# First similarities without the products of zeros between them, and the last output tile copied and stored in two halves

## What was changed

The four calls of `similarities` keep their products; the first three pass no tile for the products of zeros, so nine of twelve are gone. The last output tile is copied in two halves of 256 columns with a semaphore each, and stored by two DMAs.

```diff
--- before.py
+++ after.py
@@ -253,6 +253,7 @@
         y_wide_ready = sem("y_wide_ready")
         y_rest_ready = sem("y_rest_ready")
         y_ready = sem("y_ready")
+        y_last_ready = sem("y_last_ready")
         stored = sem("stored")
 
         inv_dram = nc.dram_tensor("inv_dram", (S,), f32, kind="Internal").ap()
@@ -477,7 +478,12 @@
             def store(e):
                 for m in range(NT):
                     sp.wait_ge(y_ready, NT * (e - 2) + m + 1)
-                    sp.dma_start(out_v[NT * (e - 2) + m], y_out[:, m]).then_inc(stored, 16)
+                    if e == 3 and m == NT - 1:
+                        sp.dma_start(out_v[NT * (e - 2) + m][:, 0:N // 2], y_out[:, m, 0:N // 2]).then_inc(stored, 16)
+                        sp.wait_ge(y_last_ready, 1)
+                        sp.dma_start(out_v[NT * (e - 2) + m][:, N // 2:N], y_out[:, m, N // 2:N]).then_inc(stored, 16)
+                    else:
+                        sp.dma_start(out_v[NT * (e - 2) + m], y_out[:, m]).then_inc(stored, 16)
 
             for k in range(LAST_STEP):
                 if k + 2 < LAST_STEP:
@@ -491,7 +497,7 @@
                 if k == 3 * STEPS:
                     store(2)
             store(3)
-            sp.wait_ge(stored, 16 * 2 * NT)
+            sp.wait_ge(stored, 16 * (2 * NT + 1))
 
         @block.gpsimd
         def _(pool):
@@ -944,7 +950,11 @@
                     act.wait_ge(second_done, FT * (e + 1))
                 if e == 3:
                     act.wait_ge(stored, 16 * NT)
-                act.activation(y_out[:, m], acc[m], ACT.Copy, scale=1.0 / 6.0).then_inc(y_ready, 1)
+                if e == 3 and m == NT - 1:
+                    act.activation(y_out[:, m, 0:N // 2], acc[m][:, 0:N // 2], ACT.Copy, scale=1.0 / 6.0).then_inc(y_ready, 1)
+                    act.activation(y_out[:, m, N // 2:N], acc[m][:, N // 2:N], ACT.Copy, scale=1.0 / 6.0).then_inc(y_last_ready, 1)
+                else:
+                    act.activation(y_out[:, m], acc[m], ACT.Copy, scale=1.0 / 6.0).then_inc(y_ready, 1)
 
             o_copy(NH - 1, 0)
             for k in range(LAST_STEP):
@@ -1229,7 +1239,8 @@
                                      cent_f[:, n % H].rearrange("p r c -> p (r c)"), start=True, stop=True)
                     if j == HALF_TILES - 1:
                         last.then_inc(sims, 1)
-                    pe.matmul(between, warm[:, :], warm[:, :].unsqueeze(1).to_broadcast([P, 2, P]), start=True, stop=True)
+                    if between is not None:
+                        pe.matmul(between, warm[:, :], warm[:, :].unsqueeze(1).to_broadcast([P, 2, P]), start=True, stop=True)
 
             def similarities_third(n, k):
 
@@ -1425,15 +1436,15 @@
 
             keep_busy(6)
             pe.wait_ge(cent_copied, 3)
-            similarities(0, 0, o_ps[:, 0:2 * P])
-            similarities(0, 1, o_ps[:, 0:2 * P])
+            similarities(0, 0, None)
+            similarities(0, 1, None)
             keep_busy(6)
             pe.wait_ge(tops_ready, 2)
             for r in range(2):
                 for j in range(NT):
                     last = pe.transpose(pt_ps[2 - r][0:CLUSTERS, :].bitcast(bf16)[:, j * P:(j + 1) * P], tops[:, r, j], ident_bf[:, :])
             last.then_inc(tops_tr, 1)
-            similarities(1, 0, o_ps[:, 0:2 * P])
+            similarities(1, 0, None)
             pe.wait_ge(consts, N_CONSTS)
             pe.wait_ge(tops_copied, 1)
             pe.wait_ge(first_copied, 1)
```

## What the kernel has to compute

```python
# q, k, v: (2, 8, 768, 64); centroids: (8, 16, 64)
q_assign = argmax(q_n @ c_n.T)          # 16 clusters for each head
k_assign = argmax(k_n @ c_n.T)
scores = where(q_assign == k_assign, (q @ k.T) / 8, -1e9)
x = softmax(scores) @ v                 # -> 1536 tokens x 512
h = x @ w_in1;  x = (relu(h) + log1p(exp(-abs(h)))) @ w_out1   # d_ff 2048
h = x @ w_in2;  y = (h * clip(h + 3, 0, 6) / 6) @ w_out2       # 1536 x 512
```

## The kernel as it stood

| what | us |
|---|---|
| median of 3 runs | 753.22 (752.69 to 753.83) |
| profiled execution, its own time | 753.38 |
| profiled execution, span from first to last instruction | 751.7 |
| TensorE busy (share of the span) | 741.6 (99%) |
| VectorE / ScalarE / GpSimd busy | 527.9 / 519.9 / 548.6 |
| share of TensorE in the chain that ended last | 97% |
| mean granted TensorE clock | 0.995 of full speed |
| first transposes of `tops` on TensorE begin at | 8.30 |
| first scores complete, row maximum begins on VectorE at | 12.81 |
| last output copy on ScalarE | 748.63, for 0.60 |
| six output stores issued by SyncE | 745.86 to 749.6, each landing 2.0 after its issue |

### Profiler output for the unedited kernel

The page is one execution under the profiler, slowest core; times in us unless marked ns, Lnnn a source line. Parts: engine busy times, 40 slices in busy tenths (PEclk is TensorE's granted clock), DMA queues, the critical chain, the costliest instruction groups (busy, mean ns, idle before and its releaser), DMA issues.

```text
span 751.7 us, 13200 instructions
## 1 busy us (share of the span) xinstructions
PE 741.6 (99%) x4374; PEld 680.2 (90%) x4374; DVE 527.9 (70%) x790; ACT 519.9 (69%) x1061; POOL 548.6 (73%) x492
## 2 busy tenths in 40 slices
PE   9999999999999799999999999999999999999998
PEld 7899999999989799999999999999898988989886
DVE  6988888888887668685567867665777654555542
ACT  5788888888887777878797787764655546454443
POOL 6446659879849889797768989767997777765640
PEclk9999999999999899999999999999999999999999
DMA  7578677778761411222111312132121314112102
GB/s 207 132 173 192 158 174 192 159 176 197 175 169 23 130 57 57 73 84 66 62 57 56 99 57 72 57 88 68 56 71 57 99 57 146 65 57 88 39 29 85
DMA packets 43475, 76.19 MB, mean 101 GB/s; under 512 B 8560, under 2 KB 14928, under 8 KB 43408
## 3 DMA queue, kind: packets, MB, share of 16 engines
q1 hardware_dynamic: 43264, 75.05, 36.8%
q10 hardware_dynamic: 144, 0.30, 0.1%
HBM read 47.64 MB, written 4.67 MB: 70 GB/s over the span
## 4 chain that ended last, share of the span: by engine, by line
PE 97%; DVE 1%; ACT 1%; issue 0%; POOL 0%; ACTq 0%; DVEq 0%; POOLq 0%
PE s_ps L1349 10%; PE s_ps L1351 10%; PE s_ps L1350 10%; PE o_ps L1318 9%; PE pt_ps L1298 9%; PE s_ps L1284 5%; PE s_ps L1286 4%; PE pt_ps L1405 3%; PE pt_ps L1406 3%; PE pt_ps L1404 3%; PE s_ps L1241 2%; PE s_ps L1371 2%; PE s_ps L1406 2%; PE s_ps L1372 2%; PE s_ps L1405 2%; PE pt_ps L1371 2%
## 5 line engine op out<-in xcount | busy, mean ns | idle before, releaser
L646 POOL TENSOR_TENSOR a_lo<-w_in_raw,a_hi 128x512 fp32r<-128x512 f32 x96 | 124.0, 1304 | 68.4 <-ACT a_hi L909 67.9
L1349 PE MATMUL s_ps<-b_hi,a_hi 128*128 128x384 f32 x448 | 151.7, 339 | 4.2 <-ACT x L817 4.2
L1351 PE MATMUL s_ps<-b_hi,a_lo 128*128 128x384 f32 x448 | 151.4, 338 | 0.0
L1350 PE MATMUL s_ps<-b_lo,a_hi 128*128 128x384 f32 x448 | 151.1, 337 | 0.0
L1161 DVE TENSOR_TENSOR hid_lo<-hid,hid_hi 128x384 fp32r<-128x384 f32 x128 | 119.5, 953 | 1.7 <-ACT hid_hi L895 1.0
L652 POOL TENSOR_TENSOR w_out_lo<-w_out_raw,w_out_hi 128x512 fp32r<-128x512 f32 x64 | 91.0, 1421 | 39.8 <-ACT w_out_hi L918 39.7
L1065 DVE TENSOR_TENSOR p_lo<-pt_ps,p_hi 128x512 fp32r<-128x512 f32 x144 | 99.0, 687 | 22.3 <-ACT p_hi L800 19.6
L800 ACT ACTIVATE p_hi<-pt_ps 128x512 fp32r<-128x512 f32 x144 | 86.0, 597 | 30.0 <-PE pt_ps L1298 30.0
L1059 DVE TENSOR_REDUCE neg_max<-s_ps 128x1 f32<-128x768 f32 x96 | 91.1, 948 | 0.7
L1349 PEld LDWEIGHTS s_ps<-b_hi,a_hi 128*128 128x128 f32 x448 | 84.9, 190 | 7.1 <-issue 4.5
L791 ACT ACTIVATE probs<-s_ps,neg_max 128x768 f32<-128x768 f32 x96 | 86.3, 899 | 2.2 <-DVE neg_max L1059 1.4
(11 more groups left out here) (191 smaller groups left out, 1844.9 us busy)
## 6 DMA issues: line engine op xcount, KB each, us to landing
w_in_raw<-in_w_in SPq DMA_DIRECT2D x64, 256.0 KB, 3.4
w_out_raw<-in_w_out SPq DMA_DIRECT2D x64, 256.0 KB, 2.7
qk_raw<-in_qk SPq DMA_DIRECT2D x16, 384.0 KB, 3.5
v_raw<-in_v SPq DMA_DIRECT2D x16, 192.0 KB, 3.9
kb<-qk_lo SPq DMA_DIRECT2D x16, 192.0 KB, 2.9
inv_all<-inv_dram SPq DMA_DIRECT2D x16, 192.0 KB, 3.7
o_low<-o_sb SPq DMA_DIRECT2D x16, 192.0 KB, 2.9
out_y<-y_out SPq DMA_DIRECT2D x12, 256.0 KB, 2.7
```

Of the source, the lines that this page charges most:

```text
L646: pool.tensor_tensor(lo[:, 2 * part:2 * part + 2], raw[:, part % 2], hi[:, 2 * part:2 * part + 2].bitcast(f32), ALU.subtract).then_inc(a_r ...
L1349: pe.matmul(dst, a_h[:, a, d], b_h[:, b, d], start=opens and d == 0, stop=False, skip_group_check=True)
L1350: pe.matmul(dst, a_h[:, a, d], b_l[:, b, d], start=False, stop=False, skip_group_check=True)
L1351: last = pe.matmul(dst, a_l[:, a, d], b_h[:, b, d], start=False, stop=d == 1, skip_group_check=True)
```

## On the chip

About level: a run takes 0.26% more time than it did.

| | before | after |
|---|---|---|
| median of 22 runs, us | 753.20 (752.49 to 754.17) | 754.60 (753.10 to 757.85) |
| ratio of the times | 1 | 1.0026 (95% interval 1.0016 to 1.0036) |
| profiled execution / span, us | 753.38 / 751.7 | 755.88 / 754.2 |
| mean granted TensorE clock of that execution | 0.995 | 0.991 |

The kernel became slower by 0.26%, and the median hides how. The 22 times of after lie on three levels with nothing between them: 11 at 753.1 to 753.9, 4 at 755.3 to 755.9, 7 at 757.5 to 757.9. Those of before are all under 754.2. The means are 753.18 and 755.21. Of the 2.0 us between them the top level brings 1.42 (7/22 of 4.47), the middle one 0.43 (4/22 of 2.35) and the lowest 0.19. The profiled execution is one of the middle level.

The account below looks back on a forecast made before the run. TensorE, busy for 99% of the span, was taken as the bound. About 0.2 us gained at the start, nothing for pair 1 and zero at the tail, off 753.22, gave 753.0 us, range 752.0 to 754.3 (8 in 10).

Parts of the forecast that it names:

- A gain of 0.2 us up to the first row maximum: Kernel start: everything up to the first row maximum moves earlier by about 0.2 us, and TensorE keeps that afterwards.
- The way to a slower kernel: Between 6 and 10 us, fewer columns drop TensorE to its lower clock, about 756 us; slower by over 0.2%: 0.15.
- The start itself, 0.2 us of gain: Pair 0, before the first maxima: six products without zeros are some 0.4 us shorter, but maxima turn only 0.2 earlier.
- a product without its product of zeros at 0.185 us: Similarities at the start: weight loads still pass, so a product costs about 0.185 us instead of 0.25 a pair.
- The 0.21 us that VectorE had waited: Second half of pair 0: VectorE waited only 0.21 us for it, so the gain is 0.2 us and no more.
- The three products of zeros of pair 1, nothing: Pair 1 at the start: they precede products waiting for ScalarE's copy of those transposes, so removing them counts nothing.
- The tail, zero: Last tile's stores: first half 0.25 us earlier, second 0.1 later, DMA engines full; zero, within 0.3 either way.

## Afterwards

### Why the prediction was wrong

The prediction was 753.0 us with a range of 752.0 to 754.3 and 15% for a slower kernel. Measured were 754.6 us against 753.2, slower by 0.26% (0.16 to 0.36). Main cause: the nine products of zeros had kept TensorE's clock up at the start of the kernel. Without them it falls at 8 or 12 us from 2.4 to 1.2 GHz, or rises late, and in half of the executions that costs 2 us or more. With those nine gone and the tail untouched the kernel took 754.04 us with 5 of 11 executions over 755, as the full change has 11 of 22; with only the tail changed it took 753.41 against 753.16, and none was over 755.

- **A gain of 0.2 us up to the first row maximum, "and TensorE should keep that for the rest".** This is the step that failed. It took the durations of before as given and asked only where the removed work lay on the chain. But the removed work held the clock. In the trace of after TensorE ran at 0.50 of full speed from 8.0 to 18.3 us, which put the first transposes of the probabilities 3.2 us back and, after a gain of 0.66 us at the long wait near 250 us, the end of the span 2.5 us.
- **The way to a slower kernel** was named rightly: fewer columns, lower clock, about 756 us. Its chance was too small and its form too simple. There are three levels. In the lowest, 753.1 to 753.9, the clock falls too: in a trace of the full change that took 753.03 us, and in one of the nine gone alone at 753.25, it was low from 12.2 to 15.6 us, which put the first transposes of the probabilities 0.5 and 0.7 us back. All eleven executions of that level have a mean clock of 0.995 and none is under 753.0, where 10 of the 22 of before are. Where it falls at 8 us the time is 755.3 to 755.9. The third, 757.5 to 757.9, carries 1.42 of the 2.0 us between the means. A kernel that lacked the same nine and six more ahead of the similarities was caught there, at 757.68 us: TensorE had not reached the upper level before about 20 us, and took 2.77 us for similarities that take 1.53. That the full change's own top level is the same is inferred from its time and its mean clock of 0.998, which agree; no trace is of it.
- **What TensorE did before the fall** is the sign that was there to read. It had no long gap: between 5 and 9 us of the trace of after its longest waits are 0.24 and 0.31 us, and its products and weight loads are shown as busy for most of it. What had gone by 8 us are six times 256 columns out of a stretch that otherwise loads weights for products of 32 columns. With 768 more columns of zeros gone, which only filled a wait, 5 of 5 executions were over 755 (median 756.69 us). With the nine's columns put behind the similarities the kernel took 753.46, 10 of 11 at 752.7 to 753.8. Both of these runs change TensorE's idle time along with the columns, and its busy time from 5 to 8 us had itself gone from 2.97 to 2.46 of 3 us. Against idle time as the cause stands one trace, of the kernel with only the last tile split and all products of zeros in place: there TensorE was at the upper level as early, was busy for 2.55 of those 3 us and had waits of 0.58 and 0.24 us, and the clock held. That the products of zeros held the clock is shown; that they did it by their columns, and not by leaving TensorE less idle, rests on one execution beside one and is likely rather than shown.
- **Why some executions and not others.** The moment at which TensorE's pace doubles at the start moves between executions: in the trace of after the six products of 128 columns that follow the transposed centroids start at 5.11 us and take 0.50 together, in the trace of before they start at 5.21 and take 0.75. The Trainium skill, page "TensorE: Matmul & The Clock Gate", Part 1, says that the clock gate's observation runs free of the kernel, so that the point of transition differs from run to run; these two traces agree. It may also decide the level: of the four traces that lack the nine and have these six, the two in which they took 0.50 us had the clock fall at 8.0 us or before (one of them lacks six more products behind the similarities), and in the two with 0.58 and 0.64 it fell at 12.2. Nothing was run to test that. The same page, in "HAM oscillation — how this bites in real kernels", names idle gaps of the engine as what brings the clock down; here it came down with no gap over 0.31 us in the 3 us before, so the two differ and the measurement decides.
- **The start itself, 0.2 us of gain.** The direction was right and the size too large. I had put a product without its product of zeros at 0.185 us and six of them 0.4 us shorter. With the six of pair 0 gone and the clock up, the six similarities took 1.53 us in all, against 1.68 to the end of the last similarity in the chain of before: 0.15 less. One product takes 0.23 us, since its two weight loads follow each other every 0.115 us, and before it was 0.25 with the product of zeros; and only five of the six products of zeros lie ahead of the last similarity. The transposes came 0.13 us earlier (8.17 against 8.30). The 0.21 us that VectorE had waited, the limit I had set to the gain, was not reached.
- **The three products of zeros of pair 1, nothing.** Right, with its reason: with the clock up, the products behind them waited for ScalarE's copy with all nine gone, and began at 9.93 us, against 9.94 with only the six gone.
- **The tail, zero.** Right, with its reason. The first half was issued 0.26 us earlier than the whole tile had been, the second 0.16 later, and the DMA engines were full to the end; from the start of the last copy to the end of the span it is 3.09 us after 3.07.

The change had thus 0.13 us to gain and a clock to lose. It lost the clock for long, or got it late, in half of its executions, and by their mean clock for a short time in the others.

### What to carry to other kernels

Before taking out work that looks useless on TensorE, ask what passes through the array in that stretch without it, and not how busy the row says it is: weight loads and products of 32 columns fill the busy time but did not hold the clock here. Where single times fall into levels, compare the levels and their shares, not the medians alone; one profile shows one level, and a kernel with still fewer products of zeros brought the top level into a trace. If such fillers cost time, try to move them into a wait rather than drop them: with the same columns behind the similarities 10 of 11 times were within those of the kernel before. One was at 758.50, and nothing was gained on before (median 753.46 against 753.16).

### What the runs showed of the hardware that was not expected

The row of the granted clock does not show a low level at the start of an execution. It read 1.00 in stretches where TensorE ran at half pace because it had not yet risen: from 1 to 5 us (0.112 us for 128 columns, in the trace of before and in others), and up to about 20 us in the execution of 757.68 us, whose mean of 0.998 was the best of all and whose time nearly the worst. The pace of products of a known shape is the surer sign: 0.055 to 0.058 us for 128 columns is the upper level, 0.106 to 0.112 the lower.

One and the same wait can cost a long or a short low stretch. At the wait of 4.2 us ahead of the first feed-forward step the clock fell at 251.5 us in the trace of before, during the wait, and was low for 6.8 us; in that of after it fell 0.6 us after TensorE had resumed and was low for 3.4 us, and 0.66 us came back there. The spread that the kernel before shows by itself (752.2 to 754.8) goes with this: its 58 single times fall into 30 with a mean clock of 0.998, median 752.7 us, and 28 with 0.993 or 0.995, median 754.0. The kernel with only the tail changed, traced at 752.85 us and 0.998, was low there for 3.4 us; the trace of before, at 753.38 us and 0.995, for 6.8.
